# Routing by dense tile, token lists in memory, early weights for two experts, spread output scatters

### Which function is being tuned?

```python
# 1: delta-rule attention, q k v (4, 8, 768, 48), beta (4, 8, 768), chunked in the kernel
k_n = k / (norm(k) + 1e-6)
for t in range(S):
    y[:, :, t] = einsum('bhd,bhde->bhe', q[:, :, t], state)
    v_old = einsum('bhde,bhd->bhe', state, k_n[:, :, t])
    state = state + beta_t * outer(k_n[:, :, t], v[:, :, t] - v_old)
x = y as (3072 tokens, 384)
# 2: dense layer, 384 -> 2048 -> 384
h = maximum(x @ w_in, 0); x1 = h * h @ w_out
# 3: one expert of eight per token, 384 -> 1024 -> 384
logits = x1 @ w_gate
expert = argmax(logits, axis=1)
probs = exp(logits - max); probs /= probs.sum(-1) + 1e-9
for e in range(8):
    mask = expert == e
    out[mask] = probs[mask, e] * (maximum(x1[mask] @ w1[e], 0) @ w2[e])
```

### What does the change do?

The routing of a dense tile is done in the following tile (the last one's after it): arg max and gate on VectorE and ScalarE, ranks by eight small matmuls, and a running fill count per expert. GpSimd writes each token's number with indirect DMAs to a list per expert in memory. At the end one indirect read fetches the 32 lines that hold the slots, and a transpose makes `ids`. The gate travels as the 385th element of a row of x1. The weights of experts 0 and 1 are loaded from the fifth dense tile on; VectorE makes their low halves in the last tile. Gathers are issued without subtractions between them; scatters 0 to 5 are issued after the weights of experts 2 to 7, the rest after them, with a wait for landing after every fourth. Buffers used by both stages are allocated outside of them.

```diff
+            def expert_raw(e, n):                                   # SP
+                sp.wait_ge(y_out, 32 * NCH)
+                if e > 0:
+                    sp.wait_ge(lo_done, 2 * (e - 1) + n + 1)
+                w, part = halves[n]
+                sp.dma_start(raw_e[:, part], w[e]).then_inc(raw_in[n], 16)
...
+                if t == NCH - 1 and f in (12, 14):
+                    expert_raw(0, f // 2 - 6)
+                if t == NCH and f in (6, 11):
+                    expert_raw(1, f // 11)
...
+            def give_names(t):                                      # GpSimd
+                after(pool, given[t % 2], 16 * B * (t // 2))
+                pool.iota(token[t % 2][:, :], [[S, B]], base=C * t, channel_multiplier=1, **exact).then_inc(named, 1)
+                pool.wait_ge(named, t + 1)
+                pool.wait_ge(placed, t + 1)
+                for b in range(B):
+                    pool.indirect_dma_start(out=buckets[:, :],
+                                            out_offset=bass.IndirectOffsetOnAxis(ap=place_i[t % 2][:, b:b + 1], axis=0),
+                                            in_=token[t % 2][:, b:b + 1], in_offset=None,
+                                            bounds_check=NPLACE - 1, oob_is_err=False).then_inc(given[t % 2], 16)
+            for t in range(NCH - 2):
+                give_names(t)
+            pool.wait_ge(y_out, 32 * NCH)
+            for e in range(2):
+                for n, (w, part) in enumerate(halves):
+                    pool.dma_start(we_h[:, e, part], w[e]).then_inc(hi_in[e][n], 16)
+            for t in range(NCH - 2, NCH):
+                give_names(t)
...
+            pool.wait_ge(line_done, 1)
+            pool.indirect_dma_start(out=names, out_offset=None, in_=buckets.rearrange("(n p) o -> n (p o)", p=128),
+                                    in_offset=bass.IndirectOffsetOnAxis(ap=line_i[0:NS, :], axis=0),
+                                    bounds_check=EMPTY, oob_is_err=False).then_inc(names_in, 16)
...
+            def exponentials(t):                                    # ScalarE
+                act.wait_ge(sh_done, t + 1)
+                act.activation(expo[:, :, :], shifted[:, :, :], ACT.Exp).then_inc(exp_done, 1)
...
+            def expert_lo(i):                                       # VectorE, last dense tile, one per block
+                e, n, c = i // 8, i // 4 % 2, i % 4
+                if c == 0:
+                    dve.wait_ge(raw_in[n], 16 * e + 16)
+                    dve.wait_ge(hi_in[e][n], 16)
+                cols = slice(W1 * n + PART * c, W1 * n + PART * (c + 1))
+                last = dve.tensor_tensor(we_l[:, e, cols], raw_e[:, cols], we_h[:, e, cols].bitcast(F32), ALU.subtract)
+                if c == 3:
+                    last.then_inc(lo_done, 1)
...
+            def choose(t):     # six steps: top, shifted, chosen
+            def gates(t):      # three: sum, + eps, reciprocal into x1[:, :, 384]
+            def places(t):     # five, from ranks to place_i
+            def slots():       # 21 small steps, then ids from the transpose
...
-                after(pe, lg_copied, t)                             # TensorE, before a tile's transposes
+                after(pe, placed, t)
...
+            def ranks(t):                                           # TensorE
+                pe.wait_ge(chosen_done, t + 1)
+                cols = chosen[:, :, :].rearrange("p b e -> p (b e)")
+                pe.matmul(RK, upper[:, :], cols, start=True, stop=False)
+                for b in range(1, B):
+                    pe.matmul(RK[:, NE * b:], ones[:, :], cols[:, 0:NE * (B - b)], start=False, stop=False)
+                for b in range(B):
+                    last = pe.matmul(ADD, ones[:, :], cols[:, NE * b:NE * (b + 1)], start=False, stop=b == B - 1)
+                last.then_inc(ranked, 1)
...
-            weights_hi(0, 0)                                        # GpSimd, expert layer
-            weights_hi(1, 1)
-            weights_lo(0, 0, 0, 0)
-            weights_lo(0, 0, 0, 1)
-            pool.wait_ge(routed, 1)
             gather(0, FIRST)
-            weights_lo(1, 0, 1, 0)
             gather(FIRST, GROUP - 1)
-            weights_lo(1, 0, 1, 1)
             for first in range(GROUP - 1, NSLOT, GROUP):
                 gather(first, first + GROUP)
-            with pool.Fori(0, NE // 2 - 1) as j:
-                weights(2 * j + 2, j + 1, 0)
-                weights(2 * j + 3, j + 1, 1)
-            for s in range(NSLOT):
-                pool.wait_ge(y_done, s + 1)
-                pool.indirect_dma_start(out=out[:, :], ...)
+            for e in range(2, NE):
+                weights(e)
+                scatter(e - 2)
+            for s in range(NE - 2, NSLOT):
+                scatter(s)                  # and pool.wait_ge(scattered, 16 * s + 16) if s % 4 == 3
```

More of the change, by code:

```diff
@@ L30 @@
 GATE_EPS = 1e-9
+CAP = NT
+NPLACE = NE * CAP
+EMPTY = NPLACE // 128
+NS = 32
+ROW = DM + 1
+WE = KD * F2 + NF2 * DM
+W1 = KD * F2
+PART = 768
 FIRST = 3
@@ L40, in after, with delta_tiles, sb, front @@
         engine.wait_ge(semaphore, count)
-def front(nc, kT_in, qT_in, k_in, v_in, beta_in, w_raw, w_gate, w_scratch, xT_scratch, x1_scratch, logits):
+def delta_tiles(nc):
+    with ExitStack() as space:
+        def sb(name, shape):
+            return space.enter_context(nc.sbuf_tensor(name, shape, F32))
+        return dict(
+            kT=[sb(f"kT{p}", [128, NP, C]) for p in range(2)], qT=sb("qT", [128, NP, C]),
+            kk=[sb(f"kk{p}", [128, 2, NP, HC]) for p in range(2)],
+            vv=sb("vv", [128, 2 * NP, D]), sq=sb("sq", [128, 2 * NP, D]), beta=sb("beta", [128, NCH, 2 * NP]),
+            Lm=sb("Lm", [128, 2 * NP, HC]), MT=sb("MT", [128, NP, HC]), TT=sb("TT", [128, 2 * NP, HC]),
+            blocks=[sb(n, [128, 2 * NP, BLK]) for n in ("blk", "XT", "Xt", "Xn", "C1")],
+            prod=sb("prod", [128, BLK * BLK // 4]), R=sb("R", [128, NP, D]), U=sb("U", [128, NP, HC]),
+            St=[sb(f"St{p}", [128, NP, HC]) for p in range(2)], yT=sb("yT", [128, 4, TILE]),
+            stril=sb("stril", [128, HC]), triu=sb("triu", [128, HC]), small=sb("small", [128, 10, 2 * NP]))
+def front(nc, delta, experts, kT_in, qT_in, k_in, v_in, beta_in, w_raw, w_gate, w1, w2, w_scratch, xT_scratch, x1_scratch,
+          buckets, ident, ids, control):
     ctx = ExitStack()
@@ L74, in front @@
[L74 to L88, removed]
+        zero, blank = h2[0][0:1, 0:ROW], h2[1][:, 0:EMPTY]
+        upper, ones = sb("upper", [128, 128]), sb("ones_sq", [128, 128])
+        back, region = sb("back", [128, NE]), sb("region", [128, NE])
+        filled = [sb(f"filled{p}", [128, NE]) for p in range(2)]
+        lower = sb("lower", [128, NE, NE])
@@ new lines, in front @@
+        steps, slot_no = sb("steps", [128, NCOL]), sb("slot_no", [1, NSLOT])
+        slot_p, slot_q = sb("slot_p", [128, 1]), sb("slot_q", [128, 1])
+        token = [sb(f"token{p}", [128, B]) for p in range(2)]
+        line_i = sb("line_i", [128, 1], I32)
+        names = x_raw[0:NS, 2, 256:384]
+        top, total, place = (sb(n, [128, B]) for n in ("top", "total", "place"))
+        place_i = [sb(f"place_i{p}", [128, B], I32) for p in range(2)]
+        shifted, expo, chosen, rank = (sb(n, [128, B, NE]) for n in ("shifted", "expo", "chosen", "rank"))
@@ L89, in front @@
+        kT, qT, kk, vv, sq, beta = (delta[n] for n in ("kT", "qT", "kk", "vv", "sq", "beta"))
+        Lm, MT, TT, prod, R, U, St, yT = (delta[n] for n in ("Lm", "MT", "TT", "prod", "R", "U", "St", "yT"))
+        blk, XT, Xt, Xn, C1 = delta["blocks"]
+        stril, triu, small = delta["stril"], delta["triu"], delta["small"]
+        we_h, we_l, raw_e, raw_in, hi_in, lo_done = experts
         full_l, full_u = x_raw[:, 0, 0:C], x_raw[:, 0, C:2 * C]
-        stril, triu = sb("stril", [128, HC]), sb("triu", [128, HC])
@@ L107, in front @@
             "up_done", "relu_done", "hh_done", "hl_done", "down_done"))
-        acc_done, x1T_done, x1_done, x1_out, lg_done, lg_copied = (sem(x) for x in (
-            "acc_done", "x1T_done", "x1_done", "x1_out", "lg_done", "lg_copied"))
+        acc_done, x1T_done, x1_done, x1_out, lg_done = (sem(x) for x in (
+            "acc_done", "x1T_done", "x1_done", "x1_out", "lg_done"))
+        r_consts, r_step, sh_done, exp_done, chosen_done, ranked, gate_done, placed, named = (sem(x) for x in (
+            "r_consts", "r_step", "sh_done", "exp_done", "chosen_done", "ranked", "gate_done", "placed", "named"))
+        given = [sem(f"given{p}") for p in range(2)]
+        blank_done, blank_out, line_done, names_in, names_turned = (sem(x) for x in (
+            "blank_done", "blank_out", "line_done", "names_in", "names_turned"))
         in_kT, in_k = [sem(f"in_kT{p}") for p in range(2)], [sem(f"in_k{p}") for p in range(2)]
@@ L244, in _ @@
                     keys_T(t + 2)
+                if f == 6 + B and dt >= 1:
+                    store_x1(dt - 1)
```

(203 more changed lines are left out.)

198 lines of the change are left out of this document (27 added, 171 removed).

### What did one profiled run look like?

The page is one execution under the profiler, slowest core; times in us unless marked ns, Lnnn a source line. Parts: engine busy times, 40 slices in busy tenths (PEclk is TensorE's granted clock), DMA queues, the critical chain, the costliest instruction groups (busy, mean ns, idle before and its releaser), DMA issues. The chain is left out here.

```text
span 1088.9 us, 25997 instructions
## 1 busy us (share of the span) xinstructions
PE 913.0 (84%) x10359; PEld 780.7 (72%) x10360; DVE 480.9 (44%) x951; ACT 418.1 (38%) x728; POOL 186.8 (17%) x119
## 2 busy tenths in 40 slices
PE   3254999999999999999999992469279999894995
PEld 3253788788788878888888872348269999793995
DVE  6978778457546634743112114933114432130220
ACT  4223546644753474364345441012113333221231
POOL 2000000000000000000000001457455450585011
PEclk9985999999999999999999995569779999896998
DMA  7016469536733943564385515635565351622000
GB/s 285 2 39 238 150 232 394 195 128 226 270 116 118 372 151 122 193 228 139 96 283 187 197 52 234 258 109 157 172 245 212 139 205 60 244 108 86 22 21 6
DMA packets 36604, 182.13 MB, mean 167 GB/s; under 512 B 4542, under 2 KB 7780, under 8 KB 30114
## 3 DMA queue, kind: packets, MB, share of 16 engines
q1 hardware_dynamic: 30242, 144.83, 37.1%
q0 software_dynamic: 6272, 35.99, 9.1%
HBM read 154.05 MB, written 28.12 MB: 167 GB/s over the span
## 5 line engine op out<-in xcount | busy, mean ns | idle before, releaser
L604 DVE TENSOR_TENSOR h_l<-h,h_h 128x512 fp32r<-128x512 f32 x96 | 66.3, 691 | 199.9 <-ACT h_h L359 199.9
L351 ACT ACTIVATE relu<-HP 128x512 f32<-128x512 f32 x96 | 57.4, 598 | 198.9 <-PE HP L875 198.7
L886 PE MATMUL ACC<-h_h,ring 128*128 128x512 f32 x288 | 117.0, 406 | 3.1 <-DVE h_l L604 2.8
L873 PE MATMUL HP<-x_h,ring 128*128 128x512 f32 x288 | 117.8, 409 | 1.6 <-DVE x_l L597 1.6
L1222 POOL TENSOR_TENSOR we_l<-raw_e,we_h 128x3072 fp32r<-128x3072 f32 x16 | 108.1, 6771 | 52.0 <-DMA we_h<-in_w 46.1
L874 PE MATMUL HP<-x_h,ring 128*128 128x512 f32 x288 | 114.1, 396 | 0.0
L875 PE MATMUL HP<-x_l,ring 128*128 128x512 f32 x288 | 113.8, 395 | 0.0
L1023 POOL MEMSET ones_sq<- 128x128 f32 x1 | 0.2, 204 | 658.0 <-POOLq L52 658.0
L887 PE MATMUL ACC<-h_h,ring 128*128 128x512 f32 x288 | 112.7, 391 | 0.0
L888 PE MATMUL ACC<-h_l,ring 128*128 128x512 f32 x288 | 112.4, 390 | 0.0
L1360 PE MATMUL EH<-we_h,xT_h 128*128 x186 | 79.4, 427 | 31.3 <-POOL we_l L1222 29.0
(11 more groups left out here) (191 smaller groups left out, 1742.0 us busy)
## 6 DMA issues: line engine op xcount, KB each, us to landing
ring<-w_scratch SPq DMA_DIRECT2D x80, 768.0 KB, 4.5
raw_e<-in_w SPq DMA_DIRECT2D x16, 1536.0 KB, 6.7
we_h<-in_w POOLq DMA_DIRECT2D x16, 1536.0 KB, 9.9
w_scratch<-ring SPq DMA_DIRECT2D x16, 768.0 KB, 4.9
kT<-in_kT SPq DMA_DIRECT2D x6, 1024.0 KB, 11.4
kk<-in_k SPq DMA_DIRECT2D x6, 1024.0 KB, 9.5
qT<-in_qT SPq DMA_DIRECT2D x6, 1024.0 KB, 11.1
vv<-in_v SPq DMA_DIRECT2D x6, 768.0 KB, 6.5
```

The source lines that it names most:

```text
L873: pe.matmul(HP[n % 2][:, :], win_h[:, cols], x_h[:, k, :], start=k == 0, stop=False)
L886: pe.matmul(ACC[m][:, :], wout_h[:, cols], h_h[n % 2][:, :], start=f == 0, stop=False)
```

### How fast was the old version?

| | before |
|---|---|
| median of 3 runs | 1087.43 us |
| profiled execution | 1090.5 us, span 1088.9 us |
| granted clock, mean | 0.921 |
| PE / DVE / ACT / POOL busy | 84% / 44% / 38% / 17% |
| DMA | 182.13 MB, mean 167 GB/s |
| PE busy in 400 to 500 us | 99.51 of 100 |
| PE busy in 662 to 711 us | 16.23 of 49 |
| PE busy in 755 to 785 us | 14.12 of 30 |
| start of the ET transposes of two slots near the end | 1053.28, 1062.78 us |
| POOL's output scatters issued in a row | 22, from 969.05 to 997.2 us |

### Did it help?

The edit cost 1.2% of the run time.

The changed kernel takes 1099.72 us (median, 1097.04 to 1101.27) against 1086.67 us for the kernel before in the same comparison: ratio 1.0123, 95% interval 1.0105 to 1.014. It is slower; I had forecast 1039.

What follows compares the result with a forecast made beforehand. TensorE was taken as full through the dense tiles, nearly idle in routing and waiting in the expert stage. Savings of 28, 14 and 17 us against 11 added gave -48 and a forecast of 1039 us, range 1020 to 1060.

Steps and rivals of the forecast that it cites:

- ScalarE's exponentials and VectorE's stalls behind GpSimd's name scatters, 3 us: In the dense tiles: added time for exponentials on ScalarE and for VectorE stalling behind the scatters, 3 us together.
- sum of 11 us added to the dense stage: Added cost: eight small matmuls per dense tile, 8 us in five tiles, plus 3 us for exponentials and VectorE's stalls.
- Weight preparation in the last tile fits a VectorE that is a quarter busy there.: In the last dense tile: preparing early expert weights fits into VectorE's free time; no cost of its own in the sum.
- The routing chain, 28 us to be saved.: Between dense tiles and first gather: the 46 us chain gives way to shorter steps, first gather near 684, 28 us saved.
- TensorE's wait for expert 2's weights, 14 us to be saved.: Expert stage: two subtractions of 6.9 and 6.8 us among the gathers go, saving some 14 of TensorE's 24.8 us wait.
- The pause during the row of 22 output scatters, 17 us to be saved.: From 969 to 997 us TensorE loses about 23 us, clock at 0.50; groups of four with a wait bring 17 back.
- the strongest way to a slower kernel: Name scatters shut out VectorE 5 us or more per dense tile, early weights starve the ring, scatter loss remains: 1095 us.

### Why was the prediction wrong?

**The main cause.** The changed kernel writes the number of each token, four bytes, to the next free place of its expert's list in memory, with four indirect DMAs of 128 writes in each dense tile, and names of one expert are neighbours four bytes apart. While these writes are under way the other transfers slow down: in one stretch of 10 us at an unchanged DMA share of 0.98 the engines moved 118 GB/s in place of 392, and a 768 KB block of dense weights issued then took 21.2 us to land, where the kernel before needed 4.5 (median; at most 10.0). TensorE pauses behind the scatters of each of the first five tiles: 9.5 us before a matmul that needs such a block, 4.9 and 5.3 us in the middle of rows of small matmuls (for what is not shown), 13.2 us for dense weights where the early expert weights are loaded as well, and 6.3 us behind VectorE, which was waiting for an expert's weights. The granted clock falls with the pauses (0.51 in the first), and the dense stage ends at 719.1 us in place of 660.8.

With each name moved to a 64-byte line of its own, and all else kept but the longer lists and their read, the stage ended at 681.0 and the kernel took 1054.8 us instead of 1099.7; with 32 bytes from name to name 1054.6. Set against the kernel before, timed beside each, that is from 13 us slower to 30 us faster, 43 us in all. It turns the sign of the result. With the scatters taken out of the dense stage altogether it ended at 674.9. Putting only the lists eight times further apart, names still four bytes apart, gave 1085.0 us with a wide spread (1076.9 to 1089.6): some 12 of the 43 us came with the lists further apart, and the other 30 with the distance between neighbouring names. Names apart with the lists left close was not run.

What in the memory path makes neighbouring writes wait, and why other transfers wait with them, was not measured. The Trainium skill, page "DMA: Bandwidth & Descriptors", section "Specifications", gives 512 bytes as the smallest transfer at line rate and says that below it the engine does a read-modify-write. The run with the same four-byte writes spread out shows that this size alone did not make the loss here.

**The step that failed: "ScalarE's exponentials and VectorE's stalls behind GpSimd's name scatters, 3 us", in a sum of 11 us added to the dense stage.** The dense stage grew by 58.2 us. I priced the scatters by their issue on GpSimd and by the engines that share its time, and gave their writes in memory no price. The term was mis-sized because that price is missing from it. From the runs the 58.2 us part as follows: 38.1 from the close places of the names (719.1 to 681.0, names moved to 64-byte lines), 7.8 from the early expert weights (681.0 to 673.2, these taken out as well), and 12.4 for the rest (673.2 to 660.8, the kernel before), which holds the small matmuls, the exponentials and what spread-out names still cost. The last is some 6 us (681.0 against 674.9 with the scatters taken out of the stage). The 0.6 us that rows of 1540 bytes cost in that stage are in the rest too. Each end is that of one execution and good to some 4 us.

**"Weight preparation in the last tile fits a VectorE that is a quarter busy there."** True of VectorE's time, not of its order: the subtractions take 0.95 us each in blocks of 4.1 us, but one of them waited 10.3 us for its load, which had been issued among the name scatters and took 18.5 us (10.5 with names 64 bytes apart), and held TensorE up by 6.3 us. That pause came with the close names; with names 32 or 64 bytes apart it is gone. The loads behind the preparation, for which the sum had no term, were not free either: the 6 MB of high halves and 3 MB of raw weights for the low halves arrive while each block still wants 768 KB, and TensorE waited 7.0 us for dense weights in the run with names 64 bytes apart (13.2 in the changed kernel). The early weights are worth it all the same: with the loads and the low halves of experts 0 and 1 put back to the start of the expert stage in that run, the kernel took 1089.0 in place of 1054.8 us.

**The routing chain, 28 us to be saved.** Saved 24.3 (last copy of x1 to first gather 50.8 us before, 26.4 after). The missing part is again the names: the read of the lists waited 8.0 us after the last scatter's issue, and 2.0 with names 64 bytes apart, where the stretch took 22.0 us and so saved 28.8.

**TensorE's wait for expert 2's weights, 14 us to be saved.** Right: 24.8 us became 10.0.

**The pause during the row of 22 output scatters, 17 us to be saved.** It went altogether: TensorE was busy 9.9 of the 25 us from 980 to 1005, at a granted clock of 0.61, and is busy all 25 now. I had read 23 us lost at a clock of 0.50; the stretch has 15.1 us of idle time, and the clock was 0.50 only from 990 on. That the groups of four with a wait for landing did it is not shown: no run changed the scatters' spacing alone, and six scatters were moved ahead as well. The two gains in the expert stage are partly given back at its start: the wait for the first gathered rows rose from 8.5 to 16.2 us, and was 16.0 with names 64 bytes apart, so the names are not its cause. The load of expert 2's weights is now issued at 745.1 us, 0.4 us before the first gather; that the two collide is only argued.

**The range.** The forecast left out a slowdown of all transfers, and the measured time lies 40 us above the range of 1020 to 1060. As the strongest way to a slower kernel, at 1095 us, I had named that name scatters shut VectorE out and that early weights starve the ring, the buffers of prefetched dense weights. That its figure is near the measured 1099.7 is in good part luck: TensorE did starve, but the early weights cost only 7.8 us of it. VectorE was not shut out: with names 64 bytes apart it has the same scatters at its side and the dense stage loses at most 12.4 us to them and all small work.

### What carries over to other kernels?

Price a scatter of single words by what it does to the other transfers, not by its issue: place neighbouring words 32 bytes apart (nothing between 4 and 32 was tried), or put the scatter where nothing else needs the DMA engines. A DMA share near 1 with a third of the usual GB/s is the sign to look for, and it points to transfers that are under way in that stretch, also those of a few kilobytes. Work moved under a stage that is bound by TensorE is free only while that stage's own loads still arrive in time, and while no engine that feeds TensorE has to wait for the moved work's inputs.

### What did the runs show of the hardware?

- While 512 four-byte writes to memory, 2 KB in all, were under way with neighbours four bytes apart, the 16 DMA engines moved 227 and then 118 GB/s in two stretches of 10 us (403 and 392 in the kernel before). With 32 or 64 bytes from word to word the second stretch moved 364 and 365.
- Close writes with hardly any other traffic kept pace with their issue of 1.29 us per 128: the wait for landing after the last of 24 scatters was 7.1 us, after the last of four 8.0 us; spread out, 2.0 us.
- TensorE also stopped for 4.9 and 5.3 us inside rows of 128 small matmuls without a wait in the program, behind close writes (4.3 and 3.4 us with the lists further apart); with names 32 or 64 bytes apart one such stop of 2.4 us was left, with the scatters taken out of the stage none as long as 0.8. The cause is not shown.
- Rows of 1540 in place of 1536 bytes cost 0.28% (0.16 to 0.40%) of the whole kernel.
- During 22 indirect output scatters issued in a row TensorE was idle for 15 of 25 us; in the changed kernel, with six of them moved ahead and the rest in groups of four with a wait for landing, for none. No run parts the two.
